# Hashed attention with two expert layers: row-minimum passes for the maxima, another split of the low parts, and a rearranged routing chain

### Which function is being tuned?

```python
mask   = q_bucket[:, :, :, None] == k_bucket[:, :, None, :]      # buckets: signs of q@proj, k@proj
scores = np.where(mask, scale * q @ k.T, -1e9)
attn   = np.exp(scores - scores.max(-1))                         # 2 x 8 heads, 768 x 768, D = 64
x      = (attn / (attn.sum(-1) + 1e-9)) @ v                      # -> 1536 tokens x 512
expert_idx = argmax(x @ w_gate);  gate_w = softmax(x @ w_gate)[expert_idx]
for i in range(N):                                               # places in each expert, in token order
    if counts[e] < capacity: disp[e, counts[e]] = x[i]
y      = relu(disp @ w1) @ w2                                    # 8 experts, 512 -> 1024 -> 512
out[i] = gate_w[i] * y[expert_idx[i], pos[i]]
h      = out @ w_in;  result = (h * clip(h + 3, 0, 6) / 6) @ w_out   # 512 -> 2048 -> 512
```

### What does the change do?

- The maximum of each row is taken negated, into a pair whose second element is a constant; the clamp by that constant, the high part and the difference become row reductions over pairs.
- VectorE takes the high parts of tiles 0 to 2 (before 0 and 1) and the low parts of tiles 0 and 2; GpSimd takes the low parts of tiles 1, 3, 4 and 5; ScalarE the high parts of tiles 3 to 5 only.
- The copy of the mean row has its own semaphore, which only the last product of `turn_back` waits for.
- Two 1024-column splits of weights move on ScalarE from the last two heads to behind the second `gate_exp`.
- In the routing chain the shifted logits are taken later, one copy is dropped, each `hot_row` tile is announced by itself, the last `out_T` copy is divided between ScalarE and VectorE, and `hot_rows(0)` moves behind the early logits.
- TensorE gets products without use (`keep_clock`) between the small products of the routing, 32 of 512 columns in all.
- For expert 0 the first gathered tile is transposed before the second has landed, and its high and low parts are taken two blocks at a time.

```diff
 def take_max(h, c):
-    v.reduce_max(rowmax[:, h.side, c:c + 1], score_ps[c % 2][:, 0:S], AX.X).then_inc(max_taken, 1)
+    v.tensor_reduce(negrow[:, h.side, c, 0:1], score_ps[c % 2][:, 0:S], AX.X, ALU.max, negate=True).then_inc(max_taken, 1)
 def minus_max(h):
-    v.tensor_scalar(negmax[:, h.side, :], rowmax[:, h.side, :], -MASK / 2, -1.0, ALU.max, ALU.mult)
-    v.tensor_scalar(negmax_hl[:, :, 0], rowmax[:, h.side, :], -MASK / 2, -1.0, ALU.max, ALU.mult).then_inc(m_step, 1)
+    v.tensor_reduce(max_pair[:, :, 0], negrow[:, h.side, :, :], AX.X, ALU.min)
+    v.tensor_reduce(negmax_hl[:, :, 0], negrow[:, h.side, :, :], AX.X, ALU.min)
+    v.tensor_reduce(max_pair[:, :, 1].bitcast(F32R), negrow[:, h.side, :, :], AX.X, ALU.min, negate=True).then_inc(m_step, 1)
     dve.wait_ge(m_step, h.i + 1)
-    v.tensor_tensor(negmax_hl[:, :, 1], negmax[:, h.side, :], negmax_hl[:, :, 0].bitcast(F32),
-                    ALU.subtract).then_inc(negmax_ready, 1)
+        v.tensor_reduce(negmax_hl[:, :, 1], max_pair[:, :, :], AX.X, ALU.add).then_inc(negmax_ready, 1)
...
-BY_AP = C - BY_V
+HIGH_V = 3
+HIGH_A = C - HIGH_V
+LOW_P = (1, 3, 4, 5)
+LOW_V = (0, 2)
 def low_probs(h, kc):                                        # GpSimd, now for kc in LOW_P
-    pool.wait_ge(hi_done_a, h.i * BY_AP + (kc - BY_V + 1))
+    if kc < HIGH_V:
+        pool.wait_ge(hi_done_v, h.i * HIGH_V + (kc + 1))
+    else:
+        pool.wait_ge(hi_done_a, h.i * HIGH_A + (kc - HIGH_V + 1))
-def split_probs(h, count=BY_V):                              # VectorE
-    for kc in range(count):
+def split_probs(h, low=LOW_V):
+    for kc in range(HIGH_V):
         v.tensor_copy(probs_hi[:, kc, 0:S], probs[:, kc, 0:S]).then_inc(hi_done_v, 1)
+        if kc not in low:
+            continue
...
 def copy_out(h):                                             # ScalarE
-    a.activation(out_T[:, :], out_pair[0:D + 1, 0:S], ACT.Copy)
-    a.activation(mean_T[:, :], mean_T_ps.to_broadcast([D + 1, P]), ACT.Copy).then_inc(out_copied, 1)
+    a.activation(out_T[:, :], out_pair[0:D + 1, 0:S], ACT.Copy).then_inc(out_copied, 1)
+    a.activation(mean_T[:, :], mean_T_ps.to_broadcast([D + 1, P]), ACT.Copy).then_inc(mean_row_copied, 1)
...
 gate_exp(0)
-head(LAST.prev(), spare=lambda: high_parts(0, CHUNKS - 2))
-high_parts(0, CHUNKS - 1)
+head(LAST.prev())
 head(LAST, last=True)
...
-a.activation(out_T[:, :], out_pair[0:D + 1, 0:S], ACT.Copy).then_inc(out_copied, 1)
+a.activation(out_T[:, 0:BANK], out_pair[0:D + 1, 0:BANK], ACT.Copy).then_inc(out_copied, 1)
 gate_exp(1)
+for c in range(CHUNKS - BY_DVE, CHUNKS):
+    high_parts(0, c)
...
 def pick(b):                                                 # VectorE
-    v.tensor_tensor(shifted[:, ts, :], logits[:, ts, :], over_e(lmax[:, ts]), ALU.subtract).then_inc(r_shift, 1)
...
-    route(v.tensor_reduce(in_row_f[:, b, :], mine.rearrange("p c e -> p e c"), AX.X, ALU.add))
-    v.tensor_copy(in_row[:, b, :], in_row_f[:, b, :]).then_inc(r_inrow, 1)
+        v.tensor_reduce(in_row[:, b, :], mine.rearrange("p c e -> p e c"), AX.X, ALU.add).then_inc(r_inrow, 1)
+def shift_logits(b):
+    v.tensor_tensor(shifted[:, ts, :], logits[:, ts, :], over_e(lmax[:, ts]), ALU.subtract).then_inc(r_shift, 1)
 def hot_rows(b):
     for t in range(b * C, (b + 1) * C):
-        last = v.tensor_scalar(hot_row[:, t, :], row_ids[:, :], row_no[:, t:t + 1], None, ALU.is_equal)
-    last.then_inc(r_hot, 1)
+        v.tensor_scalar(hot_row[:, t, :], row_ids[:, :], row_no[:, t:t + 1], None, ALU.is_equal).then_inc(r_hot, 1)
...
-hot_rows(0)
+v.tensor_copy(out_T[:, BANK:S], out_pair[0:D + 1, BANK:S]).then_inc(out_end_copied, 1)
 route(v.tensor_reduce(early_logits[:, :, :], ...
+hot_rows(0)
...
 hot_rows(1)
+shift_logits(1)
 slots()
...
+def keep_clock(products):                                    # TensorE
+    for n in range(products):
+        mm(out_ps[1], identr[:, :], w_hi[0][:, 0:BANK], start=True, stop=True)
 def tokens(b):
-    pe.wait_ge(r_hot, b + 1)
     for t in range(b * C, (b + 1) * C):
+        pe.wait_ge(r_hot, t + 1)
+pe.wait_ge(first_lo, PIECES)
 tokens(0)
+keep_clock(9)
 count(B - 1).then_inc(r_before, 1)
+keep_clock(9)
 tokens(B - 1).then_inc(tokens_full, 1)
+keep_clock(8)
 pe.wait_ge(r_hot_gate, 1)
...
-pe.wait_ge(xs_in[0], 16 * MT)
-for j in range(DC):
-    turn_slots(0, 0, j, first=True)
-pe.wait_ge(first_lo, PIECES)
+keep_clock(2)
+for t, rows in enumerate(ROWS):
+    pe.wait_ge(*((first_tile_in, 16) if t == 0 else (xs_in[0], 16)))
+    for j in range(DC):
+        last = nc.tensor.transpose(turn_ps[j // 2][:, col:col + rows], rows_in[0:rows, ...], ident[0:rows, 0:rows])
+    if t == 0:
+        keep_clock(4)
```

More of the change, by code:

```diff
@@ L219, in hashed_attention_moe_kernel @@
         weight = at("weight", [2 * HB_ROWS, 1], F32)
-        rowmax = at("rowmax", [P, 2, C], F32)
-        negmax = at("negmax", [P, 2, C], F32)
+        negrow = at("negrow", [P, 2, C, 2], F32)
+        max_pair = at("max_pair", [P, C, 2], F32)
         alone = at("alone", [P, 2, C], F32)
@@ L254, in hashed_attention_moe_kernel @@
         gate_lo = at("gate_lo", [P, NT], F32)
-        in_row_f = at("in_row_f", [P, B, E], F32)
         in_row = at("in_row", [P, B, E], BF16)
@@ L340, in hashed_attention_moe_kernel @@
         out_copied = sem("out_copied")
+        mean_row_copied = sem("mean_row_copied")
+        out_end_copied = sem("out_end_copied")
         turned_back = sem("turned_back")
@@ L392, in hashed_attention_moe_kernel @@
         xs_in = [sem(f"xs_in{i}") for i in range(2)]
+        first_tile_in = sem("first_tile_in")
         xt_full = sem("xt_full")
@@ L539, in _ @@
                 load_part(1, s, of_expert(1, s), raw_in[s])
-            sp.wait_ge(xs_in[0], 16 * MT)
+            sp.wait_ge(xs_in[0], 16)
             for s in range(LOADS // 2, LOADS):
@@ L686, in head @@
                 if not first:
-                    for kc in range(BY_V, C):
+                    for kc in LOW_P:
                         low_probs(h.prev(), kc)
@@ L710, in _, with gather @@
                             mean_sb[:, LAST.side, :].unsqueeze(1).to_broadcast([P, C, XW]), ALU.mult).then_inc(b_step, 1)
-            def gather(e, st):
+            def gather(e, st, arrived=None):
                 g.indirect_dma_start(out=rows_in[:, (e % 2 * MT + st) * DM:(e % 2 * MT + st + 1) * DM], out_offset=None,
                                      in_=x_all, in_offset=bass.IndirectOffsetOnAxis(ap=token_i[:, e, st:st + 1], axis=0),
-                                     bounds_check=N - 1, oob_is_err=False).then_inc(xs_in[e % 2], 16)
+                                     bounds_check=N - 1, oob_is_err=False).then_inc(arrived or xs_in[e % 2], 16)
             def gather_tiles(e):
@@ L721, in gather_tiles @@
                     gather(e, st)
+            pool.wait_ge(x_stored, 16 * HEADS)
             pool.wait_ge(r_token, 1)
-            pool.wait_ge(x_stored, 16 * HEADS)
-            for e in range(3):
+            gather(0, 0, first_tile_in)
+            gather(0, 1)
+            for e in range(1, 3):
                 gather_tiles(e)
@@ L801, in head @@
             def head(h, first=False, last=False, spare=None):
-                for kc in range(BY_V, C):
+                for kc in range(HIGH_V, C):
                     if not first:
                         high_probs(h.prev(), kc)
-                    if kc == BY_V + 1 and not last:
+                    if kc == HIGH_V + 1 and not last:
                         high_qk(h.next())
@@ L846, in _ @@
             gate_exp(0)
-            head(LAST.prev(), spare=lambda: high_parts(0, CHUNKS - 2))
-            high_parts(0, CHUNKS - 1)
+            head(LAST.prev())
             head(LAST, last=True)
-            for kc in range(BY_V + 1, C):
+            for kc in range(HIGH_V, C):
                 high_probs(LAST, kc)
@@ L883, in _ @@
             a.activation(gate_T, gate_T_ps, ACT.Copy).then_inc(gate_kept, 1)
-            for j in range(DC):
-                turned_hi(0, 0, j)
+            for bank in range(2):
+                act.wait_ge(xt_full, bank * 2 + 2)
+                a.activation(xT_hi[0][:, bank * 2 * MS:(bank + 1) * 2 * MS], turn_ps[bank][:, 0:2 * MS], ACT.Copy).then_inc(xt_hi_done, 2)
             for e in range(E):
@@ L1006, in minus_max @@
                 dve.wait_ge(prep_full, h.i * 3 + 2)
-                v.tensor_scalar(negmax[:, h.side, :], rowmax[:, h.side, :], -MASK / 2, -1.0, ALU.max, ALU.mult)
-                v.tensor_scalar(negmax_hl[:, :, 0], rowmax[:, h.side, :], -MASK / 2, -1.0, ALU.max, ALU.mult).then_inc(m_step, 1)
+                v.tensor_reduce(max_pair[:, :, 0], negrow[:, h.side, :, :], AX.X, ALU.min)
+                v.tensor_reduce(negmax_hl[:, :, 0], negrow[:, h.side, :, :], AX.X, ALU.min)
+                v.tensor_reduce(max_pair[:, :, 1].bitcast(F32R), negrow[:, h.side, :, :], AX.X, ALU.min, negate=True).then_inc(m_step, 1)
                 dve.wait_ge(m_step, h.i + 1)
```

(73 more changed lines are left out.)

### What does the profiler show before the change?

How to read it: one execution, slowest core, us unless ns; L and a number is a source line. 1 busy time by engine, 2 the same in 40 slices (tenths; PEclk the granted TensorE clock), 3 DMA queues, 4 the chain that set the end, 5 groups by cost and what they waited for, 6 DMA issues and landing times.

```text
span 774.1 us, 11949 instructions
## 1 busy us (share of the span) xinstructions
PE 733.0 (95%) x4460; PEld 623.1 (80%) x4460; DVE 449.2 (58%) x771; ACT 345.2 (45%) x535; POOL 214.3 (28%) x187
## 2 busy tenths in 40 slices
PE   4899999999999985899999999999999999999996
PEld 3677787777777764799999999878888888888885
DVE  5667777777788788467666667834442223222221
ACT  2455556666556652245554444533333223232222
POOL 3146665567776651711110000000001000020002
PEclk9999999999999998699999999999999999999999
DMA  5774445444444303656556754430000000010001
GB/s 114 198 202 107 116 109 123 111 106 118 113 107 116 84 12 102 233 179 225 182 200 225 244 200 178 168 110 1 0 1 19 36 1 1 0 55 1 0 1 54
DMA packets 67482, 80.34 MB, mean 104 GB/s; under 512 B 41660, under 2 KB 44756, under 8 KB 66932
## 3 DMA queue, kind: packets, MB, share of 16 engines
q1 hardware_dynamic: 62420, 69.33, 30.7%
q0 software_dynamic: 2240, 7.34, 2.9%
q10 hardware_dynamic: 2784, 3.18, 1.2%
HBM read 56.53 MB, written 9.45 MB: 85 GB/s over the span
## 4 chain that ended last, share of the span: by engine, by line
PE 62%; issue 14%; POOL 14%; DVE 4%; DMA 2%; ACT 2%; POOLq 1%; SPq 0%; DVEq 0%; ACTq 0%
PE score_ps L1572 11%; PE score_ps L1574 11%; PE score_ps L1573 11%; POOL probs_lo L682 9%; PE out_pair L1572 7%; PE out_pair L1574 7%; PE out_pair L1573 7%; POOL x_rows L665 2%; POOL v_lo L677 1%; POOL blend L661 1%; DMA w_raw<-in_moe_w 1%; POOL w_lo L672 1%; PE prep_ps L1561 1%; PE prep_ps L1379 1%; PE out_pair L1446 1%
## 5 line engine op out<-in xcount | busy, mean ns | idle before, releaser
L682 POOL TENSOR_TENSOR probs_lo<-probs,probs_hi 128x768 fp32r<-128x768 f32 x60 | 109.3, 1851 | 96.8 <-ACT probs_hi L781 96.8
L1333 DVE SCALAR_TENSOR_TENSOR y_all<-y_all,out_pair 128x512 f32<-128x512 f32 x48 | 33.0, 688 | 138.5 <-ACT y_all L915 138.5
L1210 DVE TENSOR_TENSOR w_lo<-w_raw,w_hi 128x1024 fp32r<-128x1024 f32 x74 | 90.2, 1222 | 20.0 <-ACT w_hi L791 20.0
L1002 DVE TENSOR_REDUCE rowmax<-score_ps 128x1 f32<-128x768 f32 x96 | 89.9, 953 | 17.2 <-PE score_ps L1393 16.2
L915 ACT ACTIVATE y_all<-out_pair,three 128x512 f32<-128x512 f32 x48 | 33.1, 690 | 139.8 <-PE out_pair L1574 139.8
L751 POOL DMA_INDIRECT out<-y_all,target_i x12 | 11.9, 988 | 289.6 <-ACT y_all L930 287.7
L1572 PE MATMUL out_pair<-yT_hi,w_hi 128*128 128x512 f32 x192 | 74.8, 389 | 2.3 <-DVE yT_lo L1271 2.3
L1572 PE MATMUL score_ps<-w_hi,h_hi 128*128 128x512 f32 x192 | 75.1, 391 | 1.0 <-DVE h_lo L1340 1.0
L791 ACT ACTIVATE w_hi<-w_raw 128x1024 fp32r<-128x1024 f32 x74 | 75.3, 1055 | 0.4 <-issue 0.4
L1573 PE MATMUL score_ps<-w_lo,h_hi 128*128 128x512 f32 x192 | 74.7, 389 | 0.0
L1574 PE MATMUL score_ps<-w_hi,h_lo 128*128 128x512 f32 x192 | 74.7, 389 | 0.0
(11 more groups left out here) (226 smaller groups left out, 1710.2 us busy)
## 6 DMA issues: line engine op xcount, KB each, us to landing
w_raw<-in_moe_w SPq DMA_DIRECT2D x32, 1024.0 KB, 7.4
w_raw<-in_moe_w_in SPq DMA_DIRECT2D x4, 1024.0 KB, 5.8
w_raw<-in_moe_w_out SPq DMA_DIRECT2D x4, 1024.0 KB, 7.5
qk_raw<-in_q SPq DMA_DIRECT2D x16, 192.0 KB, 3.5
qk_raw<-in_k SPq DMA_DIRECT2D x16, 192.0 KB, 3.5
v_raw<-in_v SPq DMA_DIRECT2D x16, 192.0 KB, 2.4
k_pair<-q_ext SPq DMA_DIRECT2D x16, 192.0 KB, 3.0
k_pair<-qk_lo SPq DMA_DIRECT2D x16, 192.0 KB, 3.3
```

Source lines behind the costliest of these rows:

```text
L682: g.tensor_tensor(probs_lo[:, kc, 0:S], probs[:, kc, 0:S], probs_hi[:, kc, 0:S].bitcast(F32), ALU.subtract).then_inc(lo_done_p, 1)
L1002: v.reduce_max(rowmax[:, h.side, c:c + 1], score_ps[c % 2][:, 0:S], AX.X).then_inc(max_taken, 1)
L1210: return v.tensor_tensor(w_lo[side][:, cols], w_raw[side][:, cols], w_hi[side][:, cols].bitcast(F32), ALU.subtract)
```

### How long did it take before?

| | before |
|---|---|
| time, median of 3 runs | 777.09 us (774.84 to 778.55) |
| profiled execution, its own time | 775.94 us |
| its span | 774.1 us |
| TensorE (PE) busy | 733.0 us (95%) |
| VectorE (DVE) busy | 449.2 us (58%) |
| ScalarE (ACT) busy | 345.2 us (45%) |
| GpSimd (POOL) busy | 214.3 us (28%) |
| mean granted TensorE clock | 0.985 |

### What was predicted before the run?

TensorE was taken as nearly full in the heads, so only its gaps could go. Savings of 7 + 1.5 + 1.2 + 0.7 + 1 + 4.5 = 15.9 us gave 761 us, with a range from 753 to 769 us.

### Faster or slower?

Run time stayed within half a per cent, up by 0.41%.

The changed kernel takes 780.6 us (median of 14 runs, 776.95 to 782.16) against 777.32 us for the kernel before on the same chip: a ratio of 1.0041, with a 95% interval of 1.0029 to 1.0052. It is slower by 0.4%, where 2% faster was forecast.

A forecast was written before the change was run, and what follows sets the result against it.

The forecast's parts named there:

- the term of 0.5 us per head: Heads: closing two TensorE gaps by the new split and row minima saves 0.5 us per head over 14 heads, 7 us.
- the gap at the last tile: Heads: TensorE's last value product waits 0.3 us for GpSimd's last low part; GpSimd's start some 2 us earlier helps.
- The way to the other side: Heads: VectorE's extra cast delays maxima, TensorE waits 0.6 us more per head, fillers fail; near 784 us; slower: chance 0.04.
- The gap of 0.3 us ahead of the turned maxima: Heads: TensorE waits nearly 0.3 us for VectorE before turning the maxima; row minima shorten that chain.
- The last head: Last head: TensorE idles 2.0 of 10 us behind GpSimd; GpSimd's earlier start should give back 1.5 us.
- The routing: Routing: overlapping hot rows and token products saves about 1.2 us, dropped copy, later shift and divided copy 0.7, tile-wise turning 1.
- The clock: Routing and after, 94 us at mean clock 0.90: filling products holding the clock save up to 5.7 us, 4.5 counted.

### Why was the prediction wrong?

The forecast was 761 us, from shorter heads, a shorter last head, an overlapped routing chain and a held clock. The kernel took 780.6 us. The two profiled executions differ by 21.3 us from the difference that was forecast: 13.3 us of it in the heads, the last one included (8.5 us less forecast, 4.8 us more measured), 2.9 us in the routing and the experts (7.4 us less forecast, 4.5 us less measured), and 5.1 us in the dense layer.

**The main cause: tiles 1 and 2 changed hands.** The step that failed is the term of 0.5 us per head, 7 us in all. The forecast reasoned that GpSimd, starting with tile 1, begins 2 us earlier and that VectorE's extra cast of half a microsecond has room. The early start came, and the gap at the last tile went. But the step overlooked what runs beside what. VectorE's low part of tile 2 (what is left of the third of six tiles of probabilities when its high part is taken off) falls into GpSimd's low part of tile 1, and takes 2.48 us in place of 0.96; VectorE's maxima start that much later, and TensorE waits 0.98 us for them. A head takes 17.65 us, not 17.05. With the low parts of tiles 0 and 1 given back to VectorE and those of 2 to 5 to GpSimd, and all else as changed, the heads took 16.65 us and the kernel 767.09 us, a ratio to the kernel before of 0.9895 (0.9869 to 0.9920) in place of 1.0041. By the two ratios the exchange of the two tiles costs about 11 us; in the two profiles, ScalarE's first and last copies of a head's result stand 259.5 us apart as changed and 248.5 us with the tiles given back. That kernel lies in the forecast range, though VectorE still stood still for 5.68 us at the start of its dense layer (see below).

**It is the exchange, not the collision alone.** With GpSimd made to wait for VectorE's second low part, that part took 0.96 us again, but the heads stayed at 17.65 us and the kernel at 780.05 us: tile 1, which TensorE takes second, then came late by 0.82 us in the head read, because GpSimd needs about 1.8 us for what VectorE does in 0.96. So the loss came of running side by side, but keeping the two apart did not remove it; giving the tiles back did.

**The way to the other side was named with the right size and the wrong reason.** The forecast's counter-case was 0.6 us more per head, from VectorE's extra cast. The loss was 0.6 us, but with the cast kept and the tiles exchanged back the heads were the shortest of all, so the cast is free and the agreement in size is luck.

**The row passes and the mean's semaphore were right in direction.** The gap of 0.3 us ahead of the turned maxima closed: a pass of 0.95 us became one of 0.16 us. With the old split put back and all else as changed, a head took 16.9 us against 17.05, and the kernel 771.94 us.

**The last head was right in size.** While the last head takes its maxima, from ScalarE's last copy but two to its last but one, 17.86 us passed before and 16.39 us after: 1.47 us, with 1.5 forecast. The reason given, GpSimd's earlier start, is shown only in part: with the old split put back, and so without that start, it was already 16.81 us. What gave that 1.05 us no run parts; the splits of weights moved off ScalarE are one candidate.

**The routing was too optimistic.** The overlap of the hot rows with the token products is there: from the first hot row to the token table it took 2.80 us before and 1.63 us after, 1.2 us as forecast. But of the 2.9 us for overlap, dropped copy and tile-wise turning, plus what the clock gives there, only 1.9 us appear between the heads and the first expert: 0.1 us ahead of the hot rows, where 0.7 was forecast, and 0.6 us behind the token table, where 1 was. The fillers (the products without use that are to hold the clock) cost some of it: the first nine ran from 306.21 to 309.9 us and held the product `count` behind them, so that VectorE waited 0.50 us for its result.

**The clock was right in direction.** From the first product of expert 0 to the dense layer the kernel took 180.85 us against 183.41 us: 2.6 us of the 4.5 us forecast. The granted clock was 0.90 over 94 us before and 0.98 after. The other 1.9 us of the term should have come in the routing, whose shortfall is told above. Not all of the clock was held: two stretches of the fillers themselves showed 0.59 and 0.55, so a part of them ran at the lower level, 1.2 GHz. No run leaves out the fillers alone; but the kernel before with nothing but the new split, which has none, showed 0.89 from 306 to 400 us.

**The dense layer was not in the sum at all.** Its operations are untouched by the change, and it took 5.1 us more in the profiled run. VectorE stood still for 6.46 us behind a jump over code that never runs. With that code shortened by 36 instructions, and nothing that runs changed, the wait was gone and the kernel took 777.73 us, 1.0012 of the kernel before (0.9997 to 1.0027), about 2.3 us less by the ratios. This second cause thus accounts for about 2 us of the miss. Part of the 5.1 us goes with the granted clock: windows at 504 to 508 us and 514 to 518 us both show 0.57, where the kernel before shows 1.00. Only the second fall comes behind VectorE's wait, after TensorE had stood still for 1.97 us in place of 0.18; the first began before that wait had reached TensorE. What decides whether the clock falls there stays open: it also fell in two runs that had no such wait (the changed kernel with the old split, whose dense layer took 274.6 us, and the kernel before with the new split alone, 273.3 us), and TensorE waits at this place in every profile, for 2.2 to 3.1 us.

The two causes were not taken away together in one run.

### What carries over to other kernels?

When work is shared out anew between VectorE and GpSimd, draw up which of their operations fall side by side, and price each of them as it runs beside the other, not as it ran alone: equal counts of operations gave heads of 16.65 and of 17.65 us. Here it paid to give the engine that is slow per tile the tiles that the consumer takes last, and to let the fast one finish the first tiles in a row. A program's length can cost time far from the edit, as at the jump here: compare the stages that the change does not touch, too.

### What was not expected of the hardware?

- A low part of 128x768 on VectorE took 0.96 us alone and 2.48 us begun 0.42 us into GpSimd's own; GpSimd's four took 7.26 us undisturbed and 8.20 us so. Row maxima out of PSUM took 0.95 us beside GpSimd, as without it.
- A pass over 128x6 maxima took 0.16 us with GpSimd idle and 0.95 us beside a GpSimd operation of 0.91 us; a reduction over 128x12 took 0.16 us beside one of 1.11 us.
- VectorE stood still for 4.9 to 6.5 us behind one jump in the three kernels with 1029 or 1030 VectorE instructions, and in none of the four with 994 to 1020.
- Products without use, put in to hold TensorE's clock, ran at a granted clock of 0.55 to 0.59 themselves in part of their stretch.
